# A chunked scan whose carry is added into its first column, instead of standing in a column of its own

### What does this kernel compute?

```python
def _attn_ref(q, k, v, a_re, a_im):
    mag = np.sqrt(a_re * a_re + a_im * a_im)
    scale = np.minimum(mag, 0.999) / (mag + 1e-06)
    a_re_n, a_im_n = (a_re * scale, a_im * scale)
    for t in range(S):
        ar, ai = (a_re_n[:, :, t, :, None], a_im_n[:, :, t, :, None])
        new_re = ar * S_re - ai * S_im
        new_im = ar * S_im + ai * S_re
        kv = np.einsum('bhd,bhe->bhde', k[:, :, t], v[:, :, t])
        S_re, S_im = (new_re + kv, new_im)
        y[:, :, t] = np.einsum('bhd,bhde->bhe', q[:, :, t], S_re)
```

### What does the change do?

`t2`, `t3`, `cs` and the gate lose their two extra columns a tile and become plain, like the other tiles; `in_run(...)` and `by_tile(...)` become `half(...)` wherever the three are used. The carried angle goes to a tile of its own, `carry`, and from chunk 1 on is added to the first column of each tile of `cs` ahead of the scan. Two clears at the start of VectorE's program are gone. The tiles that lie behind the three in SBUF, the packed operands among them, move by 72 columns.

```diff
-        RUN = P + 2
-        are, aim, qn, kn, t1, mg, ep, en, sn = (at(W) for _ in range(9))
-        t2, t3, cs = (at(TILES * RUN) for _ in range(3))
+        are, aim, qn, kn, t1, t2, t3, mg, ep, en, sn, cs = (at(W) for _ in range(12))
...
-        at_end = at(TILES)
-        gate = at(HALF // P * RUN, BF16)
+        at_end, carry = at(TILES), at(TILES)
+        gate = at(HALF, BF16)
...
-            link(pool.memset(by_run(gate)[:, :, 0:2], 0.0))
+            link(pool.memset(gate.rearrange("p (j t) -> p j t", t=P)[:, :, 0:1], 0.0))
...
             def phases(n):
...
                     if n >= 1:
                         dve.wait_ge(ev("carried"), u - 1)
-                    else:
-                        dve.wait_ge(ev("runs_cleared"), 2)
-                    yield
-                    dve.tensor_tensor_scan(all_runs(t3, g), gate, all_runs(cs, g), 0.0, ALU.mult, ALU.add)                       .then_inc(ev("scanned"), 1)
+                        dve.tensor_tensor(by_tile(cs, g)[:, :, 0], by_tile(cs, g)[:, :, 0],
+                                          carry[:, 6 * g:6 * g + 6], ALU.add).then_inc(ev("carry_added"), 1)
+                        dve.wait_ge(ev("carry_added"), u - 1)
+                    yield
+                    dve.tensor_tensor_scan(half(t3, g), gate, half(cs, g), 0.0, ALU.mult, ALU.add).then_inc(ev("scanned"), 1)
                     dve.wait_ge(ev("scanned"), u + 1)
                     yield
-                    dve.tensor_scalar(by_tile(sn, g), in_run(t3, g), MAGIC, MAGIC, ALU.add, ALU.subtract).then_inc(ev("rounded"), 1)
+                    dve.tensor_scalar(half(sn, g), half(t3, g), MAGIC, MAGIC, ALU.add, ALU.subtract).then_inc(ev("rounded"), 1)
                     dve.wait_ge(ev("rounded"), u + 1)
                     yield
-                    dve.tensor_tensor(in_run(t3, g), in_run(t3, g), by_tile(sn, g), ALU.subtract).then_inc(ev("reduced"), 1)
+                    dve.tensor_tensor(half(t3, g), half(t3, g), half(sn, g), ALU.subtract).then_inc(ev("reduced"), 1)
                     dve.wait_ge(ev("reduced"), u + 1)
-                    dve.tensor_copy(by_run(cs, g)[:, :, 1], by_run(t3, g)[:, :, RUN - 1]).then_inc(ev("carried"), 1)
+                    dve.tensor_copy(carry[:, 6 * g:6 * g + 6], by_tile(t3, g)[:, :, P - 1]).then_inc(ev("carried"), 1)
...
-                    dve.tensor_tensor_scan(all_runs(t2, g), gate, all_runs(t2, g), 0.0, ALU.mult, ALU.add).then_inc(ev("levels"), 1)
+                    dve.tensor_tensor_scan(half(t2, g), gate, half(t2, g), 0.0, ALU.mult, ALU.add).then_inc(ev("levels"), 1)
...
-            for t in (cs, t2):
-                dve.memset(t.rearrange("p (j t) -> p j t", t=RUN)[:, :, 0:2], 0.0).then_inc(ev("runs_cleared"), 1)
```

More of the change, by code:

```diff
@@ L200, in by_tile @@
             return half(t, g).rearrange("p (j t) -> p j t", t=P)
[L202 to L210, removed]
         def pair(b, i):
@@ L383, in log_steps @@
                 pool.wait_ge(ev("corrections"), 2 * n + g + 1)
-                pool.tensor_tensor(in_run(t2, g), in_run(t2, g), by_tile(t1, g), ALU.subtract).then_inc(ev("log_steps"), 1)
+                pool.tensor_tensor(half(t2, g), half(t2, g), half(t1, g), ALU.subtract).then_inc(ev("log_steps"), 1)
             def pack_sines(n, g, a):
@@ L511, in log_res @@
                         act.wait_ge(ev("carried"), 2 * (n - 1) + g + 1)
-                    act.activation(in_run(t3, g), by_tile(are, g), ACT.Ln).then_inc(ev("log_re"), 1)
+                    act.activation(half(t3, g), half(are, g), ACT.Ln).then_inc(ev("log_re"), 1)
                     yield
@@ L525, in inverses @@
                     act.wait_ge(ev("log_re"), 2 * n + g + 1)
-                    act.activation(in_run(t3, g), in_run(t3, g), ACT.Exp, scale=-1.0).then_inc(ev("recips"), 1)
+                    act.activation(half(t3, g), half(t3, g), ACT.Exp, scale=-1.0).then_inc(ev("recips"), 1)
                     yield
@@ L545, in angles @@
                     act.wait_ge(ev("tangent"), 2 * n + g + 1)
-                    act.activation(in_run(cs, g), in_run(cs, g), ACT.Arctan, scale=-1.0).then_inc(ev("angles"), 1)
+                    act.activation(half(cs, g), half(cs, g), ACT.Arctan, scale=-1.0).then_inc(ev("angles"), 1)
                     act.wait_ge(ev("angles"), 2 * n + g + 1)
-                    act.activation(in_run(cs, g), in_run(cs, g), ACT.Copy, scale=1.0 / TWO_PI).then_inc(ev("in_turns"), 1)
+                    act.activation(half(cs, g), half(cs, g), ACT.Copy, scale=1.0 / TWO_PI).then_inc(ev("in_turns"), 1)
                     yield
@@ L555, in waves @@
                     act.wait_ge(ev("reduced"), u + 1)
-                    act.activation(by_tile(sn, g), in_run(t3, g), ACT.Sin, scale=TWO_PI).then_inc(ev("waves"), 1)
+                    act.activation(half(sn, g), half(t3, g), ACT.Sin, scale=TWO_PI).then_inc(ev("waves"), 1)
                     yield
-                    act.activation(in_run(cs, g), in_run(t3, g), ACT.Abs).then_inc(ev("waves"), 1)
+                    act.activation(half(cs, g), half(t3, g), ACT.Abs).then_inc(ev("waves"), 1)
                     yield
                     act.wait_ge(ev("waves"), 3 * u + 2)
-                    act.activation(in_run(cs, g), in_run(cs, g), ACT.Sin, scale=-TWO_PI, bias=half_pi[:, 0:1])\
+                    act.activation(half(cs, g), half(cs, g), ACT.Sin, scale=-TWO_PI, bias=half_pi[:, 0:1])\
                        .then_inc(ev("waves"), 1)
@@ L570, in decays @@
                         act.wait_ge(ev(f"packed{g}"), PACKS * n)
-                    act.activation(by_tile(ep, g), in_run(t2, g), ACT.Exp).then_inc(ev("decayed"), 1)
+                    act.activation(half(ep, g), half(t2, g), ACT.Exp).then_inc(ev("decayed"), 1)
                     yield
-                    act.activation(by_tile(en, g), in_run(t2, g), ACT.Exp, scale=-1.0).then_inc(ev("decayed"), 1)
+                    act.activation(half(en, g), half(t2, g), ACT.Exp, scale=-1.0).then_inc(ev("decayed"), 1)
                     yield
@@ L1137, in tangents @@
                     dve.wait_ge(ev("ratio_parts"), 2 * (2 * n + g + 1))
-                    dve.scalar_tensor_tensor(in_run(cs, g), by_tile(sn, g), 2.0, in_run(cs, g), ALU.subtract, ALU.mult)\
+                    dve.scalar_tensor_tensor(half(cs, g), half(sn, g), 2.0, half(cs, g), ALU.subtract, ALU.mult)\
                        .then_inc(ev("tangent"), 1)
@@ L1175, in halves_ @@
                         dve.wait_ge(ev("decayed"), 2 * (2 * (n - 1) + g + 1))
-                    dve.tensor_scalar(in_run(t2, g), by_tile(mg, g), 0.5, LN_CAP, ALU.mult, ALU.min).then_inc(ev("halved"), 1)
+                    dve.tensor_scalar(half(t2, g), half(mg, g), 0.5, LN_CAP, ALU.mult, ALU.min).then_inc(ev("halved"), 1)
                     yield
@@ L1191, in products @@
                         dve.wait_ge(ev("scaled"), 2 * u + a // 2 + 1)
-                        dve.tensor_tensor(by_tile(dst, g), by_tile(src, g), in_run(cs, g) if wave is cs else by_tile(sn, g), ALU.mult)\
-                           .then_inc(ev("products"), 1)
+                        dve.tensor_tensor(half(dst, g), half(src, g), half(wave, g), ALU.mult).then_inc(ev("products"), 1)
                         yield
@@ L1207, in ratio_parts @@
                 dve.wait_ge(ev("recips"), 2 * n + g + 1)
-                dve.tensor_tensor(by_tile(sn, g), by_tile(are, g), in_run(t3, g), ALU.mult).then_inc(ev("ratio_parts"), 1)
-                dve.tensor_tensor(in_run(cs, g), by_tile(aim, g), in_run(t3, g), ALU.mult).then_inc(ev("ratio_parts"), 1)
+                dve.tensor_tensor(half(sn, g), half(are, g), half(t3, g), ALU.mult).then_inc(ev("ratio_parts"), 1)
+                dve.tensor_tensor(half(cs, g), half(aim, g), half(t3, g), ALU.mult).then_inc(ev("ratio_parts"), 1)
             def first_log_steps():
@@ L1215, in first_log_steps @@
                     dve.wait_ge(ev("corrections"), g + 1)
-                    dve.tensor_tensor(in_run(t2, g), in_run(t2, g), by_tile(t1, g), ALU.subtract).then_inc(ev("log_steps"), 1)
+                    dve.tensor_tensor(half(t2, g), half(t2, g), half(t1, g), ALU.subtract).then_inc(ev("log_steps"), 1)
             def scaled(n, g, a):
```

### Where does the old version spend its time?

How to read it: one execution, slowest core, us unless ns; L and a number is a source line. 1 busy time by engine, 2 the same in 40 slices (tenths; PEclk the granted TensorE clock), 3 DMA queues, 4 the chain that set the end, 5 groups by cost and what they waited for, 6 DMA issues and landing times.

```text
span 862.2 us, 14996 instructions
## 1 busy us (share of the span) xinstructions
PE 733.8 (85%) x5481; PEld 547.4 (63%) x5481; DVE 459.3 (53%) x1204; ACT 324.0 (38%) x591; POOL 224.1 (26%) x285
## 2 busy tenths in 40 slices
PE   0068879798976349999999999999999999999997
PEld 0067779797975235656566656566656777777775
DVE  5979999999954564747473738363204400000000
ACT  8879898989611001121212111122122222222221
POOL 0464574647081010111111110103342300000000
PEclk9999899998988559999999999999999999999999
DMA  7193958869361040404050414145334999998881
GB/s 273 48 280 102 278 143 262 155 230 204 127 159 48 1 175 1 174 29 174 29 170 33 162 40 152 51 164 205 113 127 154 342 411 325 318 310 294 297 310 52
DMA packets 92828, 149.24 MB, mean 173 GB/s; under 512 B 21781, under 2 KB 70289, under 8 KB 92000
## 3 DMA queue, kind: packets, MB, share of 16 engines
q1 hardware_dynamic: 65584, 116.12, 40.3%
q0 software_dynamic: 11456, 24.03, 9.9%
q10 hardware_dynamic: 15728, 8.29, 3.5%
HBM read 112.58 MB, written 19.93 MB: 154 GB/s over the span
## 4 chain that ended last, share of the span: by engine, by line
PE 64%; DVE 17%; DMA 8%; issue 5%; SPq 3%; ACT 1%; POOL 1%; ACTq 0%; POOLq 0%; DVEq 0%
PE bank L953 16%; PE bank L966 15%; PE bank L1076 8%; PE bank L1067 8%; DMA arena<-sorted 5%; PE bank L905 5%; PE bank L839 4%; SPq L266 3%; DMA arena<-arena 3%; DVE arena L1152 2%; DVE arena L1167 2%; PE bank L990 2%; DVE arena L1158 1%; PE bank L942 1%; DVE arena L1240 1%
## 5 line engine op out<-in xcount | busy, mean ns | idle before, releaser
L953 PE MATMUL bank<-arena 128*128 128x384 f32 x384 | 143.9, 510 | 2.9 <-issue 2.8
L966 PE MATMUL bank<-arena 128*128 128x384 f32 x384 | 138.7, 496 | 0.0
L839 PE MATMUL bank<-arena 96*128 96x224 f32 (+1 forms) x384 | 88.8, 395 | 14.3 <-ACT arena L594 5.9
L1067 PEld LDWEIGHTS bank<-arena 128*128 128x128 f32 x816 | 94.1, 192 | 4.7 <-ACT arena L746 0.2
L1067 PE MATMUL bank<-arena 128*128 128x128 f32 x816 | 94.7, 275 | 0.0
L1076 PE MATMUL bank<-arena 128*128 128x384 f32 x272 | 93.4, 486 | 0.0
L1627 DVE SCALAR_TENSOR_TENSOR arena<-bank,arena 128x384 f32<-128x384 f32 x17 | 10.5, 617 | 153.4 <-PE bank L1076 153.4
L839 PEld LDWEIGHTS bank<-arena 96*128 96x128 f32 x384 | 80.0, 228 | 18.2 <-issue 15.6
L953 PEld LDWEIGHTS bank<-arena 128*128 128x128 f32 x384 | 67.5, 191 | 36.8 <-issue 4.2
L966 PEld LDWEIGHTS bank<-arena 128*128 128x128 f32 x384 | 67.9, 190 | 34.6
L392 POOL DMA_DIRECT2D arena<-arena x132 | 73.6, 569 | 50.9 <-DVE arena L1192 48.2
(11 more groups left out here) (266 smaller groups left out, 1166.1 us busy)
## 6 DMA issues: line engine op xcount, KB each, us to landing
arena<-in_moe_w SPq DMA_DIRECT2D x50, 1536.0 KB, 8.0
arena<-arena POOLq DMA_DIRECT2D x48, 144.0 KB, 3.9
arena<-arena SPq DMA_DIRECT2D x46, 144.0 KB, 4.2
arena<-in_v SPq DMA_DIRECT2D x6, 1024.0 KB, 9.7
arena<-in_a_re SPq DMA_DIRECT2D x12, 384.0 KB, 5.0
arena<-in_a_im SPq DMA_DIRECT2D x12, 384.0 KB, 5.7
arena<-in_q SPq DMA_DIRECT2D x12, 384.0 KB, 6.4
arena<-in_k SPq DMA_DIRECT2D x12, 384.0 KB, 7.6
```

The lines of the kernel that those rows point to most:

```text
L839: mm = pe.matmul(bank[i][:, to:to + width], keys[p][0:SD, j * KW + e * P:j * KW + (e + 1) * P], queries[p][0:SD, from_:from_ + width], sta ...
L953: mm = pe.matmul(pP[f % 2][:, 0:CAP], w1_sb[p][:, kt * FF + f * P:kt * FF + (f + 1) * P], xeT[p][:, kt * CAP:(kt + 1) * CAP], start=(kt == ...
L966: mm = pe.matmul((pY, pKV)[m % 2][:, 0:DM], hT[p][:, f * CAP + t * P:f * CAP + (t + 1) * P], w2_sb[p][:, f * DM:(f + 1) * DM], start=(f == ...
L1067: mm = pe.matmul(slot_hidden[f % 4][:, 0:P], w1_sb[p][:, kt * FF + f * P:kt * FF + (f + 1) * P], xeT[p][:, kt * P:(kt + 1) * P], start=(kt ...
```

### What were the times without the change?

| what | value |
|---|---|
| time, median of 3 | 863.98 us (861.94 to 867.8) |
| the profiled execution | 863.98 us, its span 862.2 us |
| busy over the span: TensorE matmul, VectorE, ScalarE, GpSimd | 733.8, 459.3, 324.0, 224.1 us |
| chain that ended last, shares: TensorE, VectorE, DMA | 64%, 17%, 8% |

### Faster or slower?

The edit cost 0.53% of the run time.

The kernel after takes 869.05 us (median of 20 runs, 863.57 to 870.77) where the kernel before took 862.55 us in its 20 runs (860.98 to 867.8). The ratio is 1.0053, with a 95% interval of 1.0037 to 1.0068: 4.6 us slower, between 3.2 and 5.9. Both kernels scatter by several us from one execution to the next, and the two medians, 6.5 us apart, overstate the change: the means of the same 20 runs are 863.5 and 868.3 us, and the mean of all 44 recorded executions of the kernel after is 867.9 us. The profiled execution of the kernel after took 862.52 us (span 860.8 us), less than any of its 20 timed runs, so its span is no measure of the change.

The account below looks back on a forecast made before the run. The prediction took VectorE to bound the six-chunk loop up to about 250 us. Adds of 1.9 us less 0.7 us on the scans gave +1.2 us on 863.98, so 865.2 us, between 861.5 and 869.

Parts of the forecast that it names:

- ten adds on the critical engine: Attention loop, chunks 1 to 5, ahead of the phase scan: ten dependent VectorE adds at 0.19 us, 1.9 us more.
- shorter scans: All 24 phase scans lose 12 of 780 columns: 28 and 31 ns less each, together 0.7 us saved.
- nothing for anything else: Plain rows instead of gapped, the two clears at the start and the code from 250 us on: no change in time.
- VectorE bounds the loop: Six chunks up to about 250 us: whatever VectorE does longer lengthens the loop nearly one for one.
- The warning for the other side: Loop: adds at 1 us each, packing transfers late and missing the slot before TensorE's scores, 874 us; slower by over 1%: 0.04.

### Why was the prediction right in direction and too small?

The prediction forecast 865.2 us, 1.2 us slower, from three terms: ten adds on the critical engine, less shorter scans, and nothing for anything else. Measured were 4.6 us more (ratio 1.0053, 1.0037 to 1.0068), and 1.0046 when measured again. The range given, 861.5 to 869 us, holds 1.0053 on 862.55 us, which is 867.1 us; the median of the 20 runs, 869.05 us, stands just outside it. That 867.1 us lies inside is owed to the width of the range and not to the sum, which gave a quarter of the change. The two terms that the sum did price fared well: with the packed operands left in their old place the change took 1.0016 of the time before (0.9993 to 1.0039), 1.4 us more.

**The main cause, and the one best shown, is the ten dependent adds on VectorE, whose order bounds the attention loop: about 2.4 of the 4.6 us.** With the packed operands left where they were before, the change without its adds took 0.9988 of the time before, with its ten adds 1.0016, and with each add tripled 1.0072. That is 2.4 us for ten adds and 7.3 us for thirty, 0.24 us each (plus or minus 0.11); the step from none to ten is by itself no larger than its uncertainty. That VectorE bounds the loop and that what it does more is paid was right: in the chunks without a long stretch at the low clock the two adds of a chunk made the distance from first scan to first scan 0.45 to 0.74 us longer. The size of the term came close: 0.19 us an add forecast, 0.24 us measured, a difference within the uncertainty. Where more than the bare length can come from was seen in one chunk of the trace, not isolated by a run: an add is itself held up by GpSimd (0.30 us instead of 0.15), and GpSimd's two subtractions, which the first scan has to wait for, took 3.59 instead of 3.32 us, with an update of the state by VectorE in between. In the trace with tripled adds TensorE was also granted less clock in the loop (0.85, against 0.90 with ten adds and 0.91 with none), and what that took is in the 0.24 us.

**The saving on the scans was about right, in the rows.** 28 and 31 ns a scan, 0.7 us in all, were forecast; the median scans got 19 and 24 ns shorter, 0.5 us in all. The change without its adds, operands in the old place, measured 1 us less than the kernel before (0.9988, 0.9963 to 1.0012), which is not clear of zero, and its attention ended at the same time (272.47 against 272.59 us).

**The step that failed is that everything else would give nothing.** It left about half of the 4.6 us out. The forecast looked at the shape of the operations and not at the addresses behind the three narrower tiles. The packed operands moved by 288 bytes; the same 144 KB transfers then took 3.5 us instead of 4.2 from issue to landing, and the DMA engines' busy share in the loop fell from about 0.71 to 0.62 for the same bytes a second. That made chunk 1 begin about 2 us sooner. But TensorE's gap moved from before a chunk's first scores (14.1 us waited for transfers, before) to behind them (16.4 us waited for ScalarE's copies, after), and in the two traces of the kernel after it ran 13 us on end at 1.2 GHz (granted 0.50 to 0.53) three times, behind three such gaps of about 5 us. Where that happened, a chunk took 42 to 43 us instead of 39.5. In the plain-tiled kernels the new place measured 0.0026 dearer without the adds (1.0014 against 0.9988) and 0.0030 dearer with them (1.0046 against 1.0016), 2.2 to 2.6 us. Side by side: 2.4 for the adds, -1.0 for the plain tiles, 2.4 for the place, 3.8 us of the 4.0 to 4.6 measured. These are differences of the same few ratios, so that they add up is no further proof.

**What stays open.** The place's share rests on two differences, each with an uncertainty of about 0.0035, so that neither is clear of zero alone; their mean of 0.0028, with 0.0025, only just is. Against it stands the kernel before with its operands moved to a like place, which lost nothing (0.9999, 0.9975 to 1.0023), though its transfers were as short and its chunk 1 began 1.9 us sooner: in its trace no long stretch at the low clock followed, and the attention ended 2.4 us sooner. Why the low clock should strike the plain-tiled kernels and not that one is not shown; three traces of the former and one of the latter are few, and the tripled adds in the old place brought a 13 us stretch too, behind a gap of only 1.89 us. Nor does the length of the gap decide: gaps of 4.4 to 5.3 us had 3 to 7 us of low clock behind them elsewhere in these traces. That the low clock lengthens those chunks is read from the traces; no run held the clock or the gap and changed the other. The chip's mean granted clock over all runs orders the kernels the same way as their times (0.944 to 0.946 for the three that lose nothing, 0.942 and 0.941 for the change with only its adds and only its new place, 0.938 for both), which fits, but shows no cause.

**The warning for the other side** was an add that costs about 1 us, through later packing. An add of 1.77 us did stand in the trace, but most of its length is a wait for GpSimd that an operation at its place had before, too: with the operands in the old place the adds took 0.27 us in the mean instead of 0.81 and the chunk was no shorter. Nor did the packing miss its slot on account of the adds: TensorE waited 13.5 us for transfers with the adds in the old place, against 14.1 before.

### What carries over to other kernels?

On an engine that is 95% busy and in order, price a small dependent operation at its full length plus its gap, and then look at what it shifts: here 0.19 us was forecast and 0.24 measured. An operation's long duration is only a cost if nothing behind it would have waited for the same thing; compare the distance between repeated points of the loop, not the operation's row. When a tile changes its width, look at every address behind it: transfers can change their time without a line of theirs being touched. And faster transfers need not make a faster loop: here they brought 2 us at the start and none over the whole, and with the plain tiles a loss, TensorE starting early and idling later, ahead of its dense work. For a change of this size one trace is one draw; look at where the clock was low in each before comparing two.

### What did the runs show of the hardware?

- The place of a transfer's destination within SBUF changed the packing transfers' time: 144 KB ones landed in 4.2 to 4.3 us (SyncE's queue) and 3.8 to 3.9 us (GpSimd's) at 32 bytes past a multiple of 64 in the arena, and in 3.4 to 3.6 and 3.2 to 3.4 us at a multiple of 64. In the seven traces beside that of the kernel before it followed the place each time, with or without the adds and with gapped or plain tiles. Three places were tried (bytes 73728, 74016 and 74240 of the arena, the middle one slow), so 64 bytes may not be the step that counts.
- A VectorE add over 128x6 elements took 0.15 us alone and 1.77 us when it began while GpSimd was subtracting in SBUF, ending 0.03 us behind it.
- TensorE kept its lower clock for 13 to 14 us of nearly unbroken work (busy 12.3 to 13.0 of 13 us) three times in the two traces of the kernel after, behind gaps of 4.9 to 5.1 us, and twice in other traces behind gaps of 2.8 and 1.9 us; behind other gaps it was low for 3 to 10 us. So the same program has chunks of 39.5 and of 42.3 us.
